# Attention, MLP and gated convolution on one core: changed-over halves of the first pair by TensorE, and its scores on both halves of the array

**Profile.** The page is one execution under the profiler, slowest core; times in us unless marked ns, Lnnn a source line. Parts: engine busy times, 40 slices in busy tenths (PEclk is TensorE's granted clock), DMA queues, the critical chain, the costliest instruction groups (busy, mean ns, idle before and its releaser), DMA issues.

```text
span 863.9 us, 13162 instructions
## 1 busy us (share of the span) xinstructions
PE 828.3 (96%) x5134; PEld 735.3 (85%) x5134; DVE 414.8 (48%) x756; ACT 309.7 (36%) x704; POOL 232.5 (27%) x154
## 2 busy tenths in 40 slices
PE   7999999999999898999999999999999999999995
PEld 4656677767777667999999999999999999999995
DVE  3456777776667674533532353235323542244236
ACT  2465666666666563323212311231123112311222
POOL 3936688778685400000000000000000000000022
PEclk9798999999999999999999999999999999999998
DMA  8557988888888715402000200020002000200001
GB/s 209 144 137 186 214 220 214 207 217 225 205 204 202 179 28 173 124 23 73 1 1 19 84 10 1 19 81 12 1 19 80 13 1 19 68 1 1 19 19 36
DMA packets 68621, 79.69 MB, mean 92 GB/s; under 512 B 12497, under 2 KB 51665, under 8 KB 68561
## 3 DMA queue, kind: packets, MB, share of 16 engines
q1 hardware_dynamic: 67456, 78.19, 35.0%
q10 hardware_dynamic: 1104, 0.67, 0.3%
HBM read 44.18 MB, written 9.44 MB: 62 GB/s over the span
## 4 chain that ended last, share of the span: by engine, by line
PE 76%; DMA 9%; DVE 5%; SPq 4%; issue 2%; POOL 2%; ACT 2%; ACTq 0%; DVEq 0%
PE ps_y L830 8%; PE ps_y L831 8%; PE ps_y L832 8%; PE ps_h L831 7%; PE ps_h L832 7%; PE ps_h L830 7%; PE ps_out L771 6%; PE ps_turn L751 5%; PE ps_scores L728 3%; PE ps_ring L831 3%; PE ps_ring L830 3%; PE ps_ring L832 3%; DMA x_tok<-x_scratch 3%; DMA spare<-in_w_ch 3%; PE ps_scores L729 2%
## 5 line engine op out<-in xcount | busy, mean ns | idle before, releaser
L1164 DVE SCALAR_TENSOR_TENSOR h_lo<-ps_h,h_hi 128x384 fp32r<-128x384 f32 x96 | 53.5, 557 | 291.6 <-ACT h_hi L985 291.6
L1081 DVE TENSOR_REDUCE neg_max<-ps_scores 128x1 f32<-128x576 f32 (+1 forms) x160 | 120.2, 751 | 97.0 <-PE ps_scores L729 78.3
L985 ACT ACTIVATE h_hi<-ps_h 128x384 fp32r<-128x384 f32 x96 | 47.2, 492 | 319.7 <-PE ps_h L832 319.7
L934 ACT ACTIVATE probs<-ps_scores,neg_max 128x576 f32<-128x576 f32 (+1 forms) x160 | 118.3, 739 | 96.8 <-DVE neg_max L1081 95.3
L830 PE MATMUL ps_y<-h_hi,w_hi 128*128 128x384 f32 x384 | 129.8, 338 | 0.0
L830 PE MATMUL ps_h<-normed_hi,w_hi 128*128 128x384 f32 x384 | 129.0, 336 | 0.0
L832 PE MATMUL ps_y<-h_hi,w_lo 128*128 128x384 f32 x384 | 128.4, 334 | 0.0
L832 PE MATMUL ps_h<-normed_hi,w_lo 128*128 128x384 f32 x384 | 128.4, 334 | 0.0
L831 PE MATMUL ps_y<-h_lo,w_hi 128*128 128x384 f32 x384 | 128.3, 334 | 0.0
L831 PE MATMUL ps_h<-normed_lo,w_hi 128*128 128x384 f32 x384 | 128.3, 334 | 0.0
L635 POOL TENSOR_TENSOR rstd<-moments,eps 128x1 f32<-128x1 f32 x18 | 3.4, 190 | 413.9 <-DVE moments L1128 413.2
(11 more groups left out here) (135 smaller groups left out, 1322.7 us busy)
## 6 DMA issues: line engine op xcount, KB each, us to landing
raw<-in_qk SPq DMA_DIRECT2D x15, 576.0 KB, 5.5
swapped<-in_qk SPq DMA_DIRECT2D x60, 144.0 KB, 6.1
x_tok<-x_scratch SPq DMA_DIRECT2D x31, 256.0 KB, 3.2
qk<-parts SPq DMA_DIRECT2D x28, 256.0 KB, 4.4
spare<-in_w_ch SPq DMA_DIRECT2D x13, 512.0 KB, 4.3
qk<-parts SPq DMA_DIRECT2D x14, 432.0 KB, 4.5
qk<-parts SPq DMA_DIRECT2D x42, 144.0 KB, 4.8
out_dram<-spare SPq DMA_DIRECT2D x24, 192.0 KB, 1.9
```

The lines of the kernel that those rows point to most:

```text
L934: act.activation(p[0:rows, h, :].rearrange("p (c n) -> p c n", c=2), ps_scores[h][0:rows, :, 0:NC], ACT.Exp, bias=neg_max[0:rows, par, t, ...
L985: act.activation(h_hi[:, f % 2, :], ps_h[f % 2][:, 0:CH], ACT.Relu).then_inc(h_hi_ready, 1)
L1081: dve.tensor_reduce(neg_max[0:rows, pair % 2, t, h:h + 1], ps_scores[h][0:rows, :, 0:NC], AX.XY, ALU.max, negate=True).then_inc(max_ready, 1)
L1164: dve.scalar_tensor_tensor(out=h_lo[:, f % 2, :], in0=ps_h[f % 2][:, 0:CH], scalar=0.0, in1=h_hi[:, f % 2, :].bitcast(F32), op0=ALU.max, o ...
```

**Old kernel.**

- median of 3 runs: 863.29 us (860.03 to 864.25)
- the profiled execution, its own time: 865.73 us
- its span in the trace: 863.9 us
- mean granted clock of TensorE: 0.982 of full speed
- busy: PE, DVE, ACT, POOL: 828.3, 414.8, 309.7, 232.5 us
- attention (16 pairs): about the first 330 us of the span

**Reference program.**

```python
# q, k, v: (4, 8, 576, 64) float32
q_rot, k_rot = rotate(q), rotate(k)          # [x1*cos - x2*sin, x1*sin + x2*cos], halves of 32 features
scores = q_rot @ k_rot.T / sqrt(64)
attn = softmax(scores)
x = concat_heads(attn @ v)                    # (4, 576, 512)
xn = (x - mean) / sqrt(var + 1e-6) * g_ln
x = x + relu(xn @ w_ch1) @ w_ch2              # 512 -> 2048 -> 512
gate = sigmoid(causal_conv5(x, conv_w))
out = (gate * (x @ w_val)) @ w_out
```

**Modification.**

- `load_half` with its four changed-over transfers per array is gone. SP loads raw k, then the identity and a second 128 x 128 matrix beside it that exchanges neighbouring blocks of 32 (`swap_sb`; `ident` in DRAM is now 128 x 256), then the first 128 queries and the other 448 on semaphores of their own. PE multiplies k (two products of 288 columns) and q (128 and 448 columns) by that matrix into banks of PSUM that are still free, and DVE takes the changed-over operand from there.
- DVE's rotation has three parts of three operations: k, the first 128 queries, the other 448. PE's (0,0) waits for the first six operations, (0,1) for all nine, and so does `load_qk(2)`.
- PE's 10 products on zeros become 3 ahead of these products and 3 behind them.
- Pair 0 has a doubled copy too (`double(0)`, five transfers, placed in `spare` behind the first slab's place); from its third tile on, its units run on both halves as in pair 1.
- SP's order: `double(0)` comes before `load_qk(2)`; the load of conv_w moves from ACT's queue to SP's, behind `load_qk(2)`. ACT no longer loads the identity.

```diff
-WARM = 10
+WARM = (3, 3)
+DOUBLED_FROM = (2, 0)
...
+        swapped_k = ps_scores[1][:, :, 0:NC]
+        swapped_q = [ps_turn[0][:, 0:P], ps_turn[1][:, 0:S - P]]
...
-        other = x_tok[:, :, :].rearrange("p a n -> p (a n)")[:, 0:S + NC]
+        other = [spare[:, 2 * S + SLAB:3 * S + SLAB + NC],
+                 x_tok[:, :, :].rearrange("p a n -> p (a n)")[:, 0:S + NC]]
...
-            def load_half(half, loaded):
-                sp.dma_start(raw[0][:, half, :], qk[0:P, half, :]).then_inc(loaded, 16)
-                for n in range(4):
-                    sp.dma_start(swapped[0][n * HALF:(n + 1) * HALF, half, :],
-                                 qk[(n ^ 1) * HALF:((n ^ 1) + 1) * HALF, half, :]).then_inc(loaded, 16)
-
...
                 if pair == 2:
-                    sp.wait_ge(first_prepared, 6)
+                    sp.wait_ge(first_prepared, 9)
...
-            def double():
-
-                sp.wait_ge(prepared, prepared_by(1))
-                q, k = own[1][:, 0, :], own[1][:, 1, :]
+            def double(pair):
+
+                if pair == 0:
+                    sp.wait_ge(first_prepared, 9)
+                else:
+                    sp.wait_ge(prepared, prepared_by(pair))
+                q, k = own[pair][:, 0, :], own[pair][:, 1, :]
...
-            load_half(1, k_loaded)
-            load_half(0, q_loaded)
+            sp.dma_start(raw[0][:, 1, :], qk[0:P, 1, :]).then_inc(k_loaded, 16)
+            sp.dma_start(id_swap[:, :], ident).then_inc(ident_loaded, 16)
+            for n, cols in enumerate((slice(0, P), slice(P, S))):
+                sp.dma_start(raw[0][:, 0, cols], qk[0:P, 0, cols]).then_inc(q_loaded[n], 16)
             load_qk(1)
             load_v(0)
+            double(0)
             load_qk(2)
+            sp.dma_start(conv_sb[:, :, :], conv_w.rearrange("(k p) w -> p k w", p=P)).then_inc(conv_loaded, 16)
...
                 if pair == 0:
-                    double()
+                    double(1)
...
-                    else:
-                        pe.wait_ge(doubled, 5 * 16)
                 at_least(pe, probs_ready, UNITS * pair + 2 * t + h - 1)
-                if pair == 1:
+                if pair == 0 and t == 1 and h == 0:
+                    pe.wait_ge(first_prepared, 9)
+                if pair < NATIVE and t == DOUBLED_FROM[pair] and h == 0:
+                    pe.wait_ge(doubled[pair], 5 * 16)
+                if pair < NATIVE and t >= DOUBLED_FROM[pair]:
...
             pe.wait_ge(cleared, 1)
-            for _ in range(WARM):
-                pe.matmul(ps_out[:, :], zeros[:, 0, 0:P], zeros[:, 1, 0:512], start=True, stop=True)
+            zero_products(WARM[0])
+            pe.wait_ge(ident_loaded, 16)
+            pe.wait_ge(k_loaded, 16)
+            for c in range(2):
+                last_one = pe.matmul(swapped_k[:, c, :], swap_sb, raw[0][:, 1, c * NC:(c + 1) * NC], start=True, stop=True)
+            last_one.then_inc(changed_over, 1)
+            for n, cols in enumerate((slice(0, P), slice(P, S))):
+                pe.wait_ge(q_loaded[n], 16)
+                pe.matmul(swapped_q[n], swap_sb, raw[0][:, 0, cols], start=True, stop=True).then_inc(changed_over, 1)
+            zero_products(WARM[1])
...
-            act.dma_start(id_sb[:, :], ident).then_inc(ident_loaded, 16)
             act.dma_start(g_tile[:, :], g_ln).then_inc(g_loaded, 16)
-            act.dma_start(conv_sb[:, :, :], conv_w.rearrange("(k p) w -> p k w", p=P)).then_inc(conv_loaded, 16)
...
+            places = [(1, slice(0, S), swapped_k), (0, slice(0, P), swapped_q[0]),
+                      (0, slice(P, S), swapped_q[1])]
+            for at, (half, cols, changed) in enumerate(places):
+                by_cos, by_sin = raw[0][:, half, cols], swapped[0][:, half, cols]
+                sin_part = sin_sb[:, half, cols]
...
+                dve.wait_ge(changed_over, at + 1)
+                dve.tensor_tensor(by_cos, by_cos, cos_sb[:, half, cols], ALU.mult).then_inc(first_prepared, 1)
+                dve.tensor_tensor(by_sin, changed, sin_part, ALU.mult).then_inc(first_prepared, 1)
                 dve.wait_ge(first_prepared, 3 * at + 2)
-                dve.tensor_tensor(own[0][:, half, :], by_cos, by_sin, ALU.add).then_inc(first_prepared, 1)
+                dve.tensor_tensor(own[0][:, half, cols], by_cos, swapped[0][:, half, cols], ALU.add).then_inc(first_prepared, 1)
```

More of the change, by code:

```diff
@@ L220, in program @@
         x_t = spare[:, KT * CH:].rearrange("p (k s n) -> p k s n", k=KT, s=SEGS)
-        id_sb = sb("ident", [P, P])
+        id_swap = sb("ident", [P, 2 * P])
+        id_sb, swap_sb = id_swap[:, 0:P], id_swap[:, P:]
         g_tile = sb("g_ln", [P, KT])
@@ L298, in program @@
         k_loaded = sem("k_loaded")
-        q_loaded = sem("q_loaded")
+        q_loaded = [sem(f"q_loaded{n}") for n in range(2)]
+        changed_over = sem("changed_over")
         tables_loaded = sem("tables_loaded")
@@ L314, in program @@
         prepared = sem("prepared")
-        doubled = sem("doubled")
+        doubled = [sem(f"doubled{n}") for n in range(2)]
         stacked = [sem(f"stacked{n}") for n in range(2)]
@@ L488, in stack @@
                             sp.dma_start(to, part).then_inc(stacked[par], 16)
-            def double():
-                sp.wait_ge(prepared, prepared_by(1))
-                q, k = own[1][:, 0, :], own[1][:, 1, :]
+            def double(pair):
[4 more added lines that the diff above has]
+                q, k = own[pair][:, 0, :], own[pair][:, 1, :]
                 low, high = slice(0, D), slice(D, P)
[L495 to L498, removed]
+                moves = [((high, 0, S), q[low, :]), ((high, S, S + NC), k[low, NC:]), ((low, 0, S), q[high, :]),
+                         ((low, S, S + TAIL), k[high, FULL * P:]), ((low, S + TAIL, S + NC), k[high, 0:NC - TAIL])]
+                for (to, begin, end), part in moves:
+                    sp.dma_start(other[pair][to, begin:end], part).then_inc(doubled[pair], 16)
             def store(pair):
@@ L707, in scores @@
                         if c == h:
-                            q = own[1][half, 0, start:start + rows]
-                            k = own[1][half, 1, 0:NC] if h == 0 else own[1][half, 1, NC - TAIL:FULL * P]
+                            q = own[pair][half, 0, start:start + rows]
+                            k = own[pair][half, 1, 0:NC] if h == 0 else own[pair][half, 1, NC - TAIL:FULL * P]
                         else:
-                            q, k = other[half, start:start + rows], other[half, S:]
+                            q, k = other[pair][half, start:start + rows], other[pair][half, S:]
                         last_one = pe.matmul(ps_scores[h][0:rows, c, 0:NC], q, k, start=True, stop=True)
@@ L803, in turn_rows, with zero_products @@
                 last_one.then_inc(x_turned, 1)
+            def zero_products(count):
+                for _ in range(count):
+                    pe.matmul(ps_out[:, :], zeros[:, 0, 0:P], zeros[:, 1, 0:512], start=True, stop=True)
             pe.wait_ge(cleared, 1)
-            for _ in range(WARM):
-                pe.matmul(ps_out[:, :], zeros[:, 0, 0:P], zeros[:, 1, 0:512], start=True, stop=True)
+            zero_products(WARM[0])
[8 more added lines that the diff above has]
+            zero_products(WARM[1])
             for pair in range(PAIRS + 1):
@@ L1062, in _ @@
             dve.memset(sums[:, :, :, :], 1.0).then_inc(cleared_sums, 1)
-            for at, (half, loaded) in enumerate(((1, k_loaded), (0, q_loaded))):
-                by_cos, by_sin = raw[0][:, half, :], swapped[0][:, half, :]
-                dve.wait_ge(loaded, LOADS)
+            places = [(1, slice(0, S), swapped_k), (0, slice(0, P), swapped_q[0]),
[3 more added lines that the diff above has]
+                sin_part = sin_sb[:, half, cols]
                 if half == 1:
+                    by_sin, sin_part = (x.rearrange("p (c n) -> p c n", c=2) for x in (by_sin, sin_part))
                     dve.wait_ge(tables_loaded, 2 * 16)
@@ L1247, in tables @@
     cos, sin = np.cos(freqs).T, np.sin(freqs).T
-    named = {"cos": np.concatenate([cos, cos] * 2), "sin": np.concatenate([-sin, sin] * 2), "ident": np.eye(P)}
+    swap = np.kron(np.eye(P // D), np.kron([[0, 1], [1, 0]], np.eye(HALF)))
+    named = {"cos": np.concatenate([cos, cos] * 2), "sin": np.concatenate([-sin, sin] * 2), "ident": np.concatenate([np.eye(P), swap], axis=1)}
     return {name: np.ascontiguousarray(x, dtype=np.float32) for name, x in named.items()}
```

2 lines of the change are left out of this document (removed).

**Outcome.** New time over old: 0.9931, so faster.

| | before | after |
|---|---|---|
| median of 20 runs each | 864.58 us (856.83 to 873.43) | 856.89 us (851.64 to 862.17) |
| ratio, 95% interval | | 0.9931 [0.9907, 0.9954] |
| profiled execution, its span | 865.73, 863.9 | 852.18, 850.3 |

The kernel is 0.7% faster. The forecast was 857.7.

The account below looks back on a forecast made before the run. A chain mostly of PE work bounds the kernel, with pair 0 slowed by half clock. Earlier scores and doubled units bring pair 1 from 37.3 to 31.7: 863.3 - 5.6 = 857.7 us, range 852.8 to 861.2.

Parts of the forecast that it names:

- rival 4: Behind pair 0, at the weight-slab waits: shifted work meets more clock falls, 3.6 us each; three give 868.5; chance 0.05.
- Part 1: Start of pair 0: PE's exchange replaces eight loads, first scores at 10.9 instead of 13.11, 2.2 us earlier.
- three zero products end at about 6.1: PE's start in pair 0: six records of zero products, the first four at the slow clock, end at about 6.1.
- The split costs nothing while those 1.34 cover it: DVE's separate rotation of 448 queries, 1.8 us, hides in the 1.34 between first scores and first maxima.
- Part 2: Pair 0 from tile 2: six units on both halves, worth about 2 us at full speed, without waiting for the doubling.
- The fall and the return: Clock in pair 0: falls at 15.0, returns at 24.5 in the doubled tiles; saves 5.6 us.
- returning a tile sooner 7: Clock in pair 0: a return one tile earlier than forecast saves 7 us instead of 5.6.
- Rival 2: Pair 0: doubled tiles don't bring the clock back before pair 1; saved 0.4, 862.9 us; chance 0.09.
- Part 3: SP's and POOL's queues: POOL's second pair starts near 21.5, and SP is free for the tokens at 42.8.
- the cap on the gain: First tokens' store, 52.74 before: SP free at 42.8 limits what the start can hand on to 9.9 us.
- Rival 1: Pair 0: the clock stays up throughout, saving 9.3 us, 854.0 us; chance 0.26.
- rival 3: SP's queue or late landings (doubling, or stacking of pair 2) hide the gain: saved 1 to 3, about 861.5; chance 0.10.

Follow-up runs that it names:

- experiment 5: The kernel after, unchanged, measured again: 856.33 us, ratio 0.9893.
- experiment 3: The kernel after plus two zero products in PE's idle stretch between scores (1,0) and (0,1): 853.51 us, ratio 0.9844.
- experiment 7: The kernel after with 5 zero products ahead of the exchange instead of 3: 863.72 us, ratio 0.9963.
- Experiment 4: The kernel before plus two zero products in PE's idle stretch before (0,1), nothing else: 855.10 us, ratio 0.9836; repeated, 852.64 and 855.33 us.
- experiment 6: The kernel after plus two zero products before (0,1), and POOL's start on pair 1 held until pair 0's nine rotation steps end: 854.23 us, 0.9860.

**Why the prediction was right.**

The time, the range and the sign held. The mechanism held in both profiles of the kernel after: the clock falls once more in pair 0 and comes back in the doubled tiles. That the time came within 0.8 us was in part luck. The forecast took 5.6 from 863.3, and the longer series put the kernel before at 864.58 and the gain at 7.7 (6.0 by the ratio). The saving at the tokens' store, which was to be the whole, was 6.9 in one profile and 2.9 in the other, and in both the span gained more than that, in profiles without the two falls that the old one has behind pair 0. The forecast had no term for them but its rival 4, which let them only grow.

- **Part 1.** PE's products: first scores foretold at 10.9, measured 11.16; DVE's start 7.3 and 7.33; first maxima 12.25 and 12.50; (0,1) 14.0 and 14.26. But this was one execution of several kinds. The step "three zero products end at about 6.1" takes the moment of the clock's first rise from one profile; where it came later they ended at 7.3 (experiment 5).
- **The operation priced at nothing.** "The split costs nothing while those 1.34 cover it" left out that the same change starts POOL 3 us earlier, at 12.39 (the prediction's own estimate was 13.2, 1.1 behind the end of the rotation; measured, 0.4). In three of the profiles (experiments 3, 5 and 7) DVE's last step was held by 1.8 to 2.3 us. The old kernel had POOL at 15.3, behind the rotation.
- **Part 2.** A slow doubled unit 1.25, measured 1.26; at full clock 0.69 and 0.71. No wait for the doubling, as said.
- **The fall and the return.** Foretold 15.0 and 24.5, measured 15.2 and 22.1, so 6.9 us saved instead of 5.6, which is the variant "returning a tile sooner 7"; in experiment 5, 17.4 and 27.7, and 2.9 saved. The reason given for the fall was an idle stretch and half-array units behind it. Experiment 4 confirms the first as needed and shows that the second doesn't do it alone; the idle stretches at 74 and 94 show that the first doesn't always do it either. Rival 2, a clock that stays low to pair 1, came in no profile with doubled units. In experiment 4 units on half the array, with transposes between them, kept 1.00. The rule of the Trainium skill on transposes (TensorE: Matmul & The Clock Gate, Part 4), that they don't count as busy in the same way, doesn't decide in such a mix.
- **Part 3.** POOL's second pair 21.5, measured 22.8, inside the bounds; SP free at 42.8 and 44.2; the cap on the gain 9.9 and so in truth 8.6. It didn't bind at 6.9. Rival 1's 9.3 lay under the foretold cap and over the measured one, so it was priced 0.7 too high, and experiment 6 did meet the cap.
- **Rivals 3 and 4.** No queue held the first store in either profile of the kernel after, so rival 3's mechanism wasn't seen, though its size (1 to 3 saved at that store) was, in experiment 5, by DVE's held step and the longer low stretch. Rival 4's falls are real: over the 44 runs of the old kernel beside the experiments the mean clock and the time go together (correlation -0.93). That the change brings more of them wasn't seen.

The profile had also an answer that the prediction didn't draw: if the fall costs 6 us in pair 0 and an idle stretch of 1.7 us is part of what brings it, two products in that stretch are worth about as much as the change.

**What to carry to other kernels.**

Before making start-up work shorter, look at the granted clock behind it: here two useless products in an idle stretch of 1.7 us gave 1.3 to 1.6%, and everything the change removed gave 0.7. In the denser pairs behind it stretches as long brought a fall 7 times in 23, so the sparse start is the first place to fill. When a change lets one engine start earlier, list what now runs beside it, and price shared access and the queue behind each moved transfer, not only the transfer. Compare many executions: here one pair of profiles said 13.6 us, the medians 7.7.

**What the runs showed that I had not expected.**

The clock's first rise lies anywhere between 4.8 and 8.0 us after the span's start in the 14 profiles of all versions, so start-up rows of one profile are one draw. DVE's operation with two SBUF operands and POOL's exclude each other (2.60 us for 0.63, and 2.96 for 2.61 the other way round), while DVE's operation with one operand in PSUM ran beside POOL in its usual 0.62. And an idle PE of 3.0 us, waiting for a transfer in doubled tiles, brought the clock down in the one profile that has it, while idle stretches of 1.7 and 2.1 us in the dense pairs of experiment 4 did not.
